# Three of six transposes set singly among the value products of an attention slot, together with a split first head and a new order in experts and MLP

## The chip, the cores and the metric

One core of one Trainium2 chip runs the whole program. The metric is the device time of that core in microseconds (us); smaller is better.

## The reference, cut to what matters

```python
attn: q, k, v (2, 8, 768, 64); bucket = sign bits of q @ proj and k @ proj (6 bits)
      scores = q @ k.T / 8, -1e9 where the buckets differ; softmax; @ v
moe:  x (1536, 512), top-1 of 8 experts with a gate: relu(x @ w1[e]) @ w2[e], w1 512x1024
mlp:  h = x @ w_in (512x2048); g = max(h, 0) + log1p(exp(-|h|)); out = g @ w_out
```
All of it is float32. The kernel gets there by splitting an operand into a rounded high part and the low rest (fp32r), so that one product becomes three.

## The kernel before, in words

Five engines have queues written out by hand, and semaphores join them; every engine runs its queue strictly in the written order. TensorE (PE) multiplies and transposes, ScalarE (ACT) copies and takes exponentials, VectorE (DVE) takes maxima and low parts, GpSimd (POOL) splits operands, SyncE (SP) issues DMAs.

**Attention** is 96 slots, one for 128 queries of one of 16 heads, 12 slots to a `body`. Slot s on PE is: 4 score products of slot s+2 (L1384), 4 value products of an older slot (`values`, L1413, into ps6), in some slots the folding of a finished output (`fold_out`, L1424, in every third slot, u % 3 == 1) or the hash of a later head (`hash_qk`, L1361, every sixth), and last the 6 transposes of the slot's probabilities (`transpose_probs`, L1390) into two halves g = 0, 1 of one PSUM tile, psA[2]. ACT copies each half to its high part (`high_pT`, L675), DVE takes the low part (`low_pT`, L956) and raises `pTl_ready[g]`; only then may PE write that half again, for the next slot. Both copies of half 0 come ahead of those of half 1. Each group of 3 slots ends a value sum; in the slot with u % 3 == 0 ACT first waits for the last of its value products and copies ps6 out (`take_oT`, L684), and only then does its `high_pT` (L694 ff., the queue of ACT, which the change leaves alone):

```python
if u % TPGR == 0 and not (first and u < TPB):
    take_oT(j * 4 + u // TPGR - 2, u // TPGR % 2)
high_pT(j, s, u, 0)
high_pT(j, s, u, 1)
```
Below, the slot with u % 3 == 0 is called the take slot, the one after it the fold slot, the third the last slot of a group.

**Start**: the first head is split by ACT and DVE as a whole (L702 to L712, L1100 to L1110), the others by POOL. SP issues 8 small moves of hash rows ahead of the load of the third head (raw, L338).

**Experts**: for each tile of 128 tokens PE does 24 products with w1 (`w1_products`), turns both halves of the hidden rows and the rows of the tile before (`turn_h`, `turn_y`: 12 transposes), and does 24 products with w2 (`w2_products`, L1589 to L1593). **MLP**: 48 steps, each 12 products with w_in (L1646), the softplus spread over ACT, DVE and POOL, 12 products with w_out (L1660 to L1662; the last two steps L1695 to L1697).

Of the kernel before, what the change touches and what calls it, by code (L numbers as in the profile page):

```python
# [13 lines left out]
P = 128  # L14
# [24 lines left out]
LAG = 2  # L39
# [15 lines left out]
def build(nc, qk, v, proj, modality_id, fold_gate, modality_bias, w1, w2, w_in, w_out, out):  # L55
    ctx = ExitStack()
    with ctx:
# [273 lines left out]
        def _(sp):  # L331
            def load_raw(i, par):
# [3 lines left out]
                if type(i) is int and i == 2:  # L336
                    sp.wait_ge(scores_done, 1)
                sp.dma_start(raw[par][:, :], qk[i]).then_inc(raw_in[par], 16)  # L338
# [32 lines left out]
            load_v(1, 1)  # L371
            sp.wait_ge(zeroed, 4)
# [13 lines left out]
            for i in range(2, HEADS):  # L386
                if i >= 4:
                    move_rows(i - 2, i % 2)
                load_raw(i, i % 2)
# [247 lines left out]
        def _(act):  # L637
# [66 lines left out]
            nc.scalar.activation(Q1[0][0:D, :], raw[0][0:D, :], ACT.Copy, scale=-SCALE).then_inc(first_high, 1)  # L704
            act.wait_ge(zeroed, 4)
            act.wait_ge(bits_ready, 1)
            for n in range(PIECES):
                nc.scalar.activation(Q2[0][D:D + ROWS, n * SHARE:(n + 1) * SHARE], bits[0][n * STRIP:n * STRIP + ROWS, :],
                                     ACT.Copy).then_inc(first_q_rows, 1)
            act.wait_ge(bits0k_ready, 1)  # L710
            for n in range(PIECES - 1):
                nc.scalar.activation(K2[0][D:D + ROWS, n * SHARE:(n + 1) * SHARE], bits[1][n * STRIP:n * STRIP + ROWS, :],  # L712
                                     ACT.Copy).then_inc(first_k_rows, 1)
            high_k(1, 1)
# [47 lines left out]
            def take_rows(g):  # L762

                for half, done, turned, ready in ((0, hA_done, tA_done, rA_ready), (1, hB_done, tB_done, rB_ready)):
                    act.wait_ge(done, g + 1)
                    act.wait_ge(turned, g - 1)
                    nc.scalar.activation(hrow[:, half * F // 2:(half + 1) * F // 2], psA[1][:, half, :], ACT.Copy).then_inc(ready, 1)
# [75 lines left out]
            for e in range(E):  # L843
# [7 lines left out]
                with nc.scalar.Fori(0 if e else 1, n_e) as i:  # L851
                    g = first + i
                    take_y(g - 1)
                    take_rows(g)
                    take_h(g, psA[2], tA_done, tB_done, g)
# [3 lines left out]
                    act.reg_alu(nxt, nxt, upto_e, ALU.min)  # L859
                    high_x(g + 1, nc.scalar.snap(nxt, min_val=0, max_val=B * S))  # L860


            def softplus(k, u):
# [4 lines left out]
                nc.scalar.activation(hexp[u][:, :], habs[u][:, :], ACT.Exp, scale=-1.0).then_inc(e_done, 1)  # L868
                act.wait_ge(e_done, k + 1)
# [23 lines left out]
            def mlp_step(k, u):  # L893

                if type(k) is int and k == 0:
                    split_wi(LAG, u)
                    softplus(k, u)
                    return
# [852 lines left out]
```

## Time and profile before

| | us |
|---|---|
| median of 3 runs (lowest, highest) | 734.33 (734.22, 736.65) |
| the profiled execution's own time | 735.5 |
| its span, first to last instruction | 733.3 |
| PE busy in it | 708.5 (97%) |
| DVE, ACT, POOL busy | 557.5, 489.1, 330.2 |
| granted TensorE clock, mean | 0.995 |

An execution is 2.2 us longer than its span; the profiled one lies 1.2 us over the median. Attention fills about the first 235 us of the span, routing and experts the time to 461, the MLP the rest. A busy PE is not a PE at its peak: the ends of matmuls are modelled and overlap, so times between starts say more than durations.

### The profile page before, as it was taken

What the parts mean: (1) busy time and instruction counts of PE and PEld (TensorE: products, weight loads), DVE (VectorE), ACT (ScalarE), POOL (GpSimd) and SP (SyncE); (2) the same over time, 40 slices, a digit from 0 to 9 for tenths busy, and PEclk for the clock granted to TensorE, in tenths of its full rate; (3) what the DMA queues carried; (4) which work ended last, traced back from release to release, by engine and by line L of the source; (5) the groups of instructions that cost most, each with busy time, mean ns of one, the idle gap of its engine ahead of it and who ended that gap; (6) DMA issues with size and microseconds to landing.
All of it is one profiled execution on the core that took longest, in us unless ns stands there. A gap on an engine that the chain in (4) does not pass through costs nothing. (4 is left out here: it accounts for less than half of the span.)

```text
span 733.3 us, 13069 instructions
## 1 busy us (share of the span) xinstructions
PE 708.5 (97%) x4017; PEld 605.7 (83%) x4017; DVE 557.5 (76%) x896; ACT 489.1 (67%) x918; POOL 330.2 (45%) x303
## 2 busy tenths in 40 slices
PE   4999999999999999999999999999999999999996
PEld 3899999999998688888888878788887888878884
DVE  7899999989997776358981362688878778887884
ACT  6788888878877646369972463666566566666662
POOL 7788688689641630000000000255545745457453
PEclk9999999999999999999999999999999999999998
DMA  3811111113162378059890000223233432234221
GB/s 124 300 50 45 53 49 49 47 51 136 36 233 102 102 235 296 34 188 346 323 348 0 0 29 0 58 91 110 86 100 94 152 105 95 86 94 165 86 85 58
DMA packets 40530, 85.05 MB, mean 116 GB/s; under 512 B 5584, under 2 KB 9840, under 8 KB 40496
## 3 DMA queue, kind: packets, MB, share of 16 engines
q1 hardware_dynamic: 37776, 77.01, 31.2%
q0 software_dynamic: 2000, 6.98, 2.9%
q10 hardware_dynamic: 720, 0.64, 0.3%
q8 instruction: 17, 0.28, 0.2%
q14 instruction: 17, 0.14, 0.1%
HBM read 76.82 MB, written 6.68 MB: 114 GB/s over the span
## 5 line engine op out<-in xcount | busy, mean ns | idle before, releaser
L603 POOL TENSOR_TENSOR hres<-hexp,hres 128x512 f32<-128x512 f32 x46 | 59.6, 1296 | 304.5 <-DVE hres L1282 304.4
L675 ACT ACTIVATE pTh<-psA 128x384 fp32r<-128x384 f32 x192 | 83.8, 490 | 38.6 <-PE psA L1390 37.1
L956 DVE TENSOR_TENSOR pTl<-psA,pTh 128x384 fp32r<-128x384 f32 x192 | 97.9, 551 | 11.9 <-ACT pTh L675 10.4
L1384 PE MATMUL psA<-K,Q 128*128 128x384 f32 x384 | 91.8, 362 | 3.3 <-ACT K L712 1.4
L949 DVE TENSOR_SCALAR_CACHE_REDUCE psA<-psA 128x768 f32<-128x768 f32 x96 | 91.7, 956 | 3.0 <-PE psA L1384 3.0
L659 ACT ACTIVATE probs<-psA,negmax 128x768 f32<-128x768 f32 x96 | 87.3, 910 | 2.5 <-DVE psA L949 2.5
L1230 DVE TENSOR_TENSOR wil<-rawi,wih 128x512 fp32r<-128x512 f32 x48 | 78.0, 1628 | 6.7 <-ACT wih L794 6.7
L866 ACT ACTIVATE habs<-psA 128x512 f32<-128x512 f32 x48 | 28.7, 597 | 76.8 <-PE psA L1646 76.8
L1214 DVE SCALAR_TENSOR_TENSOR hTl<-psA,hTh 128x512 fp32r<-128x512 f32 x32 | 21.4, 686 | 73.3 <-ACT hTh L774 72.9
L606 POOL TENSOR_TENSOR hsum<-hsum,hres 128x512 f32<-128x512 f32 x46 | 69.6, 1513 | 8.9 <-POOL hres L603 8.9
L1660 PE MATMUL psA<-woh,sh 128*128 128x512 f32 x184 | 72.1, 392 | 0.7 <-DVE sl L1299 0.7
L1662 PE MATMUL psA<-woh,sl 128*128 128x512 f32 x184 | 71.6, 389 | 0.0
L1661 PE MATMUL psA<-wol,sh 128*128 128x512 f32 x184 | 71.6, 389 | 0.0
L1384 PEld LDWEIGHTS psA<-K,Q 128*128 128x128 f32 x384 | 63.8, 192 | 4.9 <-issue 4.5
L1390 PEld LDWEIGHTS psA<-ident_r,probs_bits 128*128 128x128 f32 x576 | 59.3, 144 | 7.9 <-ACT probs L659 4.0
L1390 PE MATMUL psA<-ident_r,probs_bits 128*128 128x128 f32 x576 | 64.8, 248 | 0.6 <-DVE pTl L956 0.6
L1413 PE MATMUL ps<-pTh,vhl 128*128 128x384 f32 x186 | 62.8, 338 | 0.1
L1413 PE MATMUL ps<-pTl,vhl 128*128 128x384 f32 x186 | 62.5, 336 | 0.0
L1299 DVE TENSOR_TENSOR sl<-hsum,sh 128x512 fp32r<-128x512 f32 x47 | 53.5, 1138 | 1.8 <-ACT sh L880 1.8
L1646 PE MATMUL psA<-x2h,wih 128*128 128x512 f32 x192 | 51.7, 391 | 0.8 <-DVE hsum L1290 0.7
L1589 PE MATMUL ps<-w2h,hTh 128*128 128x512 f32 x128 | 51.7, 404 | 0.0
L1646 PE MATMUL psA<-x2l,wih 128*128 128x512 f32 x192 | 51.4, 389 | 0.0
(244 smaller groups left out, 1643.8 us busy)
## 6 DMA issues: line engine op xcount, KB each, us to landing
w2s<-in_moe_w SPq DMA_DIRECT2D x9, 2048.0 KB, 10.5
w1s<-in_moe_w SPq DMA_DIRECT2D x9, 2048.0 KB, 9.7
rawi<-in_moe_w_in SPq DMA_DIRECT2D x48, 256.0 KB, 2.7
rawo<-in_moe_w_out SPq DMA_DIRECT2D x48, 256.0 KB, 2.7
raw<-in_qk SPq DMA_DIRECT2D x16, 384.0 KB, 3.0
vs<-in_v SPq DMA_DIRECT2D x16, 192.0 KB, 2.4
x_rows<-X SPq DMA_DIRECT2D x1, 1728.0 KB, 6.4
x_rows<-X SPq DMA_DIRECT2D x1, 1512.0 KB, 5.5
```

What stands on the lines that cost most here:

```text
L659: nc.scalar.activation(probs[u % 2][:, :].rearrange("p (a n) -> p a n", a=2), psA[u % 2][:, :, 0:HALF], ACT.Exp, bias=negmax[:, u % 4:u % ...
L675: nc.scalar.activation(pTh[u // TPGR % 2][:, g * TPH:(g + 1) * TPH, u % TPGR * P:(u % TPGR + 1) * P], psA[2][:, g, 0:HALF].rearrange("p (t ...
L949: V.tensor_scalar(psA[u % 2][:, :, 0:HALF], psA[u % 2][:, :, 0:HALF], PENALTY, PENALTY, ALU.min, ALU.min, accum_out=negmax[:, u % 4:u % 4 ...
L956: V.tensor_tensor(pTl[u // TPGR % 2][:, g * TPH:(g + 1) * TPH, cols], psA[2][:, g, 0:HALF].rearrange("p (t n) -> p t n", t=TPH), pTh[u // ...
L1230: V.tensor_tensor(wil[u][:, :, :], rawi[u][:, :, :], wih[u][:, :, :].bitcast(F32), ALU.subtract).then_inc(wi_split, 1)
L1384: last = T.matmul(psA[u % 2][:, h, 0:HALF], qs[par][:, cols], ks[par][:, h * HALF:(h + 1) * HALF], start=start, stop=not start)
L1390: return T.transpose(out.bitcast(F32R), rows_bits, ident_r[:, :])
L1413: last = T.matmul(last_ps if type(G) is int and G == PAIRS - 1 else ps6[:, 0:COLS], vhl[gm // 2 % 2][:, kt, :], p[gm % 2][:, kt, :], start ...
L1646: last = T.matmul(hps[u], w[u][:, d, :], x[:, d, g * GTOK:(g + 1) * GTOK], start=first, stop=(w is wil and d == DC - 1))
L1660: T.matmul(acc[t], sh[u][:, cols], woh[u][:, :], start=first, stop=False)
L1661: T.matmul(acc[t], sh[u][:, cols], wol[u][:, :], start=False, stop=False)
L1662: last = T.matmul(acc[t], sl[u][:, cols], woh[u][:, :], start=False, stop=final)
```

## The change

- Attention: the first three transposes of a slot go among the value products: V V T V T V T, then fold or hash, then the other three.
- Start: the first head's queries are split and scaled in two halves; the load of the third head is issued ahead of the 8 row moves; PE does 11 products of constants into psA[2] that nothing reads (`spare`).
- Experts: the last two w1 products of a tile come after the transposes of half 0 and of y; the transposes of half 1 come after the first four w2 products; ACT and DVE take the halves in that order.
- MLP: PE waits for high parts first and for low parts where they are used; the softplus of steps 0, 1 and the last ones are ordered anew on ACT and DVE.

The core of the diff:

```diff
-                    if not (first and u < 4):
-                        values(j * 4 + (u - 4) // TPGR, (u - 4) // TPGR % 4, (u - 4) % TPGR)
+                    if first and u < 4:
+                        for kt in range(TPH):
+                            turn_probs(s, u, kt)
+                    else:
+                        G, gm, part = j * 4 + (u - 4) // TPGR, (u - 4) // TPGR % 4, (u - 4) % TPGR
+                        if part == 0:
+                            values_wait(G, gm)
+                        value(G, gm, 2 * part, pTh)
+                        value(G, gm, 2 * part, pTl)
+                        turn_probs(s, u, 0)
+                        value(G, gm, 2 * part + 1, pTh)
+                        turn_probs(s, u, 1)
+                        value(G, gm, 2 * part + 1, pTl)
+                        turn_probs(s, u, 2)
...
-                    transpose_probs(s, u)
+                    for kt in range(TPH, TPB):
+                        turn_probs(s, u, kt)
...
+            def turn_probs(s, u, kt):
+
+                g, t = kt // TPH, kt % TPH
+                if kt == 0:
+                    pe.wait_ge(exp_done, s + 1)
+                if t == 0 and not (type(s) is int and s == 0):
+                    pe.wait_ge(pTl_ready[g], s)
...
+            load_raw(2, 0)
             sp.wait_ge(zeroed, 4)
             move_rows(1, 1)
...
+            spare(7)
             pe.wait_ge(proj_ready, 1)
             hash_qk(0, 0)
...
+            spare(2)
             hash_qk(1, 1)
+            spare(2)
...
-                    w1_products(e, g)
+                    pe.wait_ge(xl_ready, g - 1)
+                    for part in range(3):
+                        w1_products(e, 0, part)
+                    for part in range(2):
+                        w1_products(e, 1, part)
+                    w1_products(e, 1, 2, range(0, 2))
                     turn_h(g, 0)
                     turn_y(g - 1)
-                    turn_h(g, 1)
-                    w2_products(e, g)
+                    w1_products(e, 1, 2, range(2, DC))
+                    w2_products(e, g, turning=True)
...
-                pe.wait_ge(wi_split, k + 1)
+                pe.wait_ge(wih_ready, k + 1)
...
-                pe.wait_ge(s_ready, k + 1)
+                pe.wait_ge(sh_ready, k + 1)
```

PE in a take slot and the beginning of the fold slot behind it, before (K and Q are the operands of scores, pTh, pTl and vhl those of values, probs_bits those of transposes):

```order
L1413 MATMUL ps<-pTh_93,vhl_91 128x384
L1413 MATMUL ps<-pTl_81,vhl_91 128x384
L1390 MATMUL psA<-ident_r,probs_bits_97 128x128 [waits pTl_ready0,exp_done]
L1390 MATMUL psA<-ident_r,probs_bits_97 128x128 x2
L1390 MATMUL psA<-ident_r,probs_bits_97 128x128 [waits pTl_ready1]
L1390 MATMUL psA<-ident_r,probs_bits_97 128x128 x2
L1384 MATMUL psA<-K_1_88,Q_1_84 128x384 [waits exp_done]
L1384 MATMUL psA<-K_1_88,Q_1_84 128x384
L1384 MATMUL psA<-K_1_90,Q_1_86 128x384 x2
L1413 MATMUL ps<-pTh_94,vhl_91 128x384 [waits pTl_ready0,pTl_ready1,oT_ready,v_split]
L1413 MATMUL ps<-pTl_82,vhl_91 128x384
L1413 MATMUL ps<-pTh_94,vhl_91 128x384
```

and now, from the last value product of the take slot on:

```order
L1439 MATMUL ps<-pTl_81,vhl_91 128x384
L1416 MATMUL psA<-ident_r,probs_bits_97 128x128
L1416 MATMUL psA<-ident_r,probs_bits_97 128x128 [waits pTl_ready1]
L1416 MATMUL psA<-ident_r,probs_bits_97 128x128 x2
L1410 MATMUL psA<-K_1_88,Q_1_84 128x384 [waits exp_done]
L1410 MATMUL psA<-K_1_88,Q_1_84 128x384
L1410 MATMUL psA<-K_1_90,Q_1_86 128x384 x2
L1439 MATMUL ps<-pTh_94,vhl_91 128x384 [waits pTl_ready0,pTl_ready1,oT_ready,v_split]
L1439 MATMUL ps<-pTl_82,vhl_91 128x384
L1416 MATMUL psA<-ident_r,probs_bits_98 128x128 [waits pTl_ready0,exp_done]
L1439 MATMUL ps<-pTh_94,vhl_91 128x384
L1416 MATMUL psA<-ident_r,probs_bits_98 128x128
```
The first transpose of the fold slot, with its wait for pTl_ready0, has moved up from behind the fold (six fp32 passes) to behind two value products, and two value products and the fold now stand behind that wait.

PE in the middle of an expert's tile (xth, xtl: the tile's rows; hrow, yrow: rows to be turned), before:

```order
L1569 MATMUL psA<-w1l_51,xth 128x512 [waits w1_split]
L1569 MATMUL psA<-w1l_51,xth 128x512 x3
L1390 MATMUL psA<-ident_r,hrow_bits 128x128 [waits rA_ready]
L1390 MATMUL psA<-ident_r,hrow_bits 128x128 x3
L1390 MATMUL ps<-ident_r,yrow_bits 128x128 [waits x2_ready,y_ready]
L1390 MATMUL ps<-ident_r,yrow_bits 128x128 x3
L1390 MATMUL psA<-ident_r,hrow_bits 128x128 [waits rB_ready]
L1390 MATMUL psA<-ident_r,hrow_bits 128x128 x3
L1589 MATMUL ps<-w2h,hTh 128x512 [waits w2_split,hAh_ready]
L1590 MATMUL ps<-w2l_55,hTh 128x512
```

and now:

```order
L1416 MATMUL psA<-ident_r,hrow_bits 128x128 [waits rA_ready]
L1416 MATMUL psA<-ident_r,hrow_bits 128x128 x3
L1416 MATMUL ps<-ident_r,yrow_bits 128x128 [waits x2_ready,y_ready]
L1416 MATMUL ps<-ident_r,yrow_bits 128x128 x3
L1623 MATMUL psA<-w1l_52,xth 128x512 [waits w1_split]
L1623 MATMUL psA<-w1l_52,xth 128x512
L1644 MATMUL ps<-w2h,hTh 128x512 [waits w2_split,hAh_ready]
L1645 MATMUL ps<-w2l_56,hTh 128x512
L1644 MATMUL ps<-w2h,hTh 128x512
L1645 MATMUL ps<-w2l_56,hTh 128x512
L1416 MATMUL psA<-ident_r,hrow_bits 128x128 [waits rB_ready]
L1416 MATMUL psA<-ident_r,hrow_bits 128x128 x3
```
The twelve transposes in one block have become a block of eight and one of four, with six products between them.

## Rows read from the trace of the kernel before

**Rows 1.** Windows: busy time (count) of PE, PEld, DVE, ACT, POOL, clock, DMA share, GB/s
```profile
50.00:100.00 50.00, 50.00 (x382) 47.82 (x381) 46.18 (x104) 41.71 (x101) 39.86 (x35) 1.00 0.15 46
```
**Rows 2.** Timeline of PE, take slot and fold slot: start, duration, engine, line, operation
```profile
102.61 0.33 PE L1413 MATMUL ps<-pTh,vhl 128*128 128x384 f32 x1
...
103.13 0.33 PE L1413 MATMUL ps<-pTl,vhl 128*128 128x384 f32 x1
103.30 0.62 PE L1390 MATMUL psA<-ident_r,probs_bits 128*128 128x128 f32 x6
103.78 0.96 PE L1384 MATMUL psA<-K,Q 128*128 128x384 f32 x4
104.57 0.33 PE L1413 MATMUL ps<-pTh,vhl 128*128 128x384 f32 x1
...
105.85 0.69 PE L1390 MATMUL psA<-ident_r,probs_bits 128*128 128x128 f32 x6
```
**Rows 3.** Timeline of weight loads, four windows of 0.01 to 0.02 us
```profile
103.39 0.14 PEld L1390 LDWEIGHTS psA<-ident_r,probs_bits 128*128 128x128 f32 x1
...
103.63 0.14 PEld L1390 LDWEIGHTS psA<-ident_r,probs_bits 128*128 128x128 f32 x1
...
103.77 0.19 PEld L1384 LDWEIGHTS psA<-K,Q 128*128 128x128 f32 x1
...
103.88 0.19 PEld L1384 LDWEIGHTS psA<-K,Q 128*128 128x128 f32 x1
```
**Rows 4.** Timeline of ACT and DVE in the take slot, and the page's groups of two lines
```profile
103.58 0.49 ACT L684 ACTIVATE oT<-ps 128x384 f32<-128x384 f32 x1
...
103.96 0.87 ACT L675 ACTIVATE pTh<-psA 128x384 fp32r<-128x384 f32 x2
...
104.48 1.02 DVE L956 TENSOR_TENSOR pTl<-psA,pTh 128x384 fp32r<-128x384 f32 x2 [0.23 <-ACT pTh L675]
...
L956 DVE TENSOR_TENSOR pTl<-psA,pTh 128x384 fp32r<-128x384 f32 x192 | 97.9, 551 | 11.9 <-ACT pTh L675 10.4
```
**Rows 5.** Timeline, a slot with one tiny product (L1440) between values and transposes
```profile
191.28 0.94 PE L1384 MATMUL psA<-K,Q 128*128 128x384 f32 x4
...
192.77 0.18 PE L1440 MATMUL ps<-sums,ones_b 128*128 128x8 bf16 x1
...
193.33 0.93 PE L1384 MATMUL psA<-K,Q 128*128 128x384 f32 x4
```
**Rows 6.** Timeline of the start, and the windows view with the granted clock (third number from the end)
```profile
17.04 1.80 POOL L508 TENSOR_TENSOR K<-raw,K 64x768 fp32r<-64x768 f32 x1 [0.28 <-POOL K L503]
...
19.06 0.67 PE L1361 MATMUL ps<-raw,hashc 128*32 128x192 f32 x8 [1.91 <-DMA raw<-in_qk]
...
20.00:21.00 1.00, 1.00 (x8) 1.00 (x7) 0.41 (x2) 0.67 (x2) 1.00 (x1) 0.50 0.91 240
...
22.59 0.48 PE L1384 MATMUL psA<-K,Q 128*128 128x384 f32 x1
```
**Rows 7.** Timeline of an expert's tile, and the page's group of its second layer
```profile
329.83 0.46 PE L1390 MATMUL psA<-ident_r,hrow_bits 128*128 128x128 f32 x4
...
330.68 0.40 PEld L1390 LDWEIGHTS psA<-ident_r,hrow_bits 128*128 128x128 f32 x4 [0.19 <-ACT hrow L767]
...
331.51 0.40 PE L1590 MATMUL ps<-w2l,hTh 128*128 128x512 f32 x1
...
L1589 PE MATMUL ps<-w2h,hTh 128*128 128x512 f32 x128 | 51.7, 404 | 0.0
```
**Rows 8.** Waits of PE: who waited for whom, us in total, times, longest
```profile
PE psA L1646 <- DVE hsum L1290: 0.7, 1, 0.7
PE psA L1695 <- DVE sl L1299: 0.7, 1, 0.7
PE psA L1660 <- DVE sl L1299: 0.7, 1, 0.7
```

More of the change, by code:

```diff
@@ L868, in softplus @@
                 nc.scalar.activation(hexp[u][:, :], habs[u][:, :], ACT.Exp, scale=-1.0).then_inc(e_done, 1)
+                if between:
+                    high(k - 1, 1 - u)
                 act.wait_ge(e_done, k + 1)
@@ L925, in _ @@
                 split_wo(k, k % 2)
-            for k in range(STEPS - 2, STEPS):
                 high(k, k % 2)
@@ L1207, in take_xT, with low_h @@
                 V.tensor_copy(xT[:, :, n * P:(n + 1) * P], turn[n % 2].rearrange("p (c n) -> p c n", c=DC)).then_inc(xT_ready, 1)
-            def low_h(g, ps):
-                for half, high, ready in ((0, hAh_ready, hA_ready), (1, hBh_ready, hB_ready)):
+            def low_h(g, ps, halves=(0, 1)):
+                for half in halves:
+                    high, ready = ((hAh_ready, hA_ready), (hBh_ready, hB_ready))[half]
                     fs = slice(half * FC // 2, (half + 1) * FC // 2)
@@ L1290, in softplus @@
                 V.scalar_tensor_tensor(hsum[u][:, :], hps[u], 0.0, hlog[u][:, :], ALU.max, ALU.add).then_inc(sum_done, 1)
+                if ends and not k:
+                    dve.wait_ge(u_done, k + 1)
+                    V.tensor_tensor(hres[u][:, :], hexp[u][:, :], hres[u][:, :], ALU.subtract).then_inc(c_done, 1)
                 if ends:
@@ L1343, in _ @@
                 split_wo(k, k % 2)
-            for k in range(STEPS - 2, STEPS):
                 low(k, k % 2)
@@ new lines, in values_wait, with value @@
+            def values_wait(G, gm):
+                pe.wait_ge(v_split, (G - gm % 2) // 2 + 1 if type(G) is int else (G - gm) // 2 + gm // 2 + 1)
+                if not (type(G) is int and G in (0, PAIRS - 1)):
+                    pe.wait_ge(oT_ready, G)
+                pe.wait_ge(pTl_ready[0], G * TPGR + TPGR)
+                pe.wait_ge(pTl_ready[1], G * TPGR + TPGR)
+            def value(G, gm, kt, p):
+                product = T.matmul(last_ps if type(G) is int and G == PAIRS - 1 else ps6[:, 0:COLS], vhl[gm // 2 % 2][:, kt, :],
+                                   p[gm % 2][:, kt, :], start=(kt == 0 and p is pTh), stop=(kt == TPB - 1 and p is pTl))
+                if kt == TPB - 1 and p is pTl:
+                    product.then_inc(pv_done, 1)
@@ L1415, in values @@
-                if part == TPGR - 1:
-                    last.then_inc(pv_done, 1)
+                    values_wait(G, gm)
+                for kt in range(part * 2, part * 2 + 2):
+                    value(G, gm, kt, pTh)
+                    value(G, gm, kt, pTl)
             def fold_out(G, gm, i):
@@ L1465, in body, with spare @@
                         hash_qk(i + 2, 1 - par)
-                    transpose_probs(s, u)
+                    for kt in range(TPH, TPB):
+                        turn_probs(s, u, kt)
+            def spare(times):
+                for n in range(times):
+                    T.matmul(psA[2][:, n % 2, :], ones_b[:, :], ones_b[:, :].unsqueeze(1).broadcast_to([P, 4, P]), start=True, stop=True)
+            pe.wait_ge(consts, 4)
+            spare(7)
             pe.wait_ge(proj_ready, 1)
```

144 lines of the change are left out of this document (79 added, 65 removed).

## The prediction

> **What bounds the kernel now.** I first read the table of busy times: PE is busy for 97% of the span, so the question is what PE's own order costs, and which waits a new order brings. The windows by stage say the same of attention: in 50 us of it PE is busy for 50.00, DVE for 46.18 and ACT for 41.71 [rows 1]. Those two engines are close behind, so a chain over them can end a wait of PE. I then read PE's timeline of two slots. Products of 384 columns start every 0.17 us: from the first to the fourth value product it is 103.13 - 102.61 = 0.52 for three [rows 2]. From the first value product of one slot to that of the next it is 104.57 - 102.61 = 1.96, eight such products (8 x 0.173 = 1.38) and six transposes, which so cost 0.58 together. No row there names a wait.
>
> What a transpose costs is its weight load. Loads of transposes start 0.08 apart ((103.63 - 103.39) / 3), and the first ordinary loads behind them 0.11 apart (103.88 - 103.77) [rows 3]. A load passes unseen only while a long product streams ahead of it. Behind something short it is seen in full. So six transposes are five seen loads of 0.08, one ordinary load of 0.11 for the score product behind them, and 0.07 left over: 0.58. A slot with one tiny product between values and transposes took 193.33 - 191.28 = 2.05 from score to score [rows 5], against 1.96 for the plain slot: whatever short thing follows a product makes the next load seen.
>
> **Part 1, attention, the weight loads.** Each slot from the fifth on has V V T V T V T, then the other three. Two transposes now have a value product behind them, whose ordinary load of 0.11 is seen; in the block each would have shown 0.08. That is +0.06 a slot. In the fold slot the third transpose has the fold behind it and shows another ordinary load: +0.09. A group of three slots so costs 0.06 + 0.09 + 0.06 = 0.21 more, and there are 30 groups with a take slot (slots 6 to 93 in threes; 192 half-copies in 96 slots [rows 4]): **+6.3 us**. From below: a single transpose costs only its stream, a third of a 384-column product, 0.06, which makes a group 0.14 cheaper, -4.2 in all. From above: the left-over 0.07 belongs to every switch back to a product, of which there are seven more a group, +14.7 on top.
>
> **Part 2, attention, the wait that moves up.** The first transpose of a slot overwrites half 0 of the transposed probabilities, so it waits for DVE's low part of the slot before. In the fold slot that chain is longest, since ACT must first copy out the value sum of the take slot, which ends with the take slot's fourth value product. The chain, from the start of that product: 0.33 its duration, 0.12 to the start of ACT's copy (103.13 + 0.33 = 103.46, copy at 103.58), 0.38 to the high part (103.96), 0.52 to the low part (104.48), 0.55 the low part of one half, 0.12 for the release of PE, as between PE and ACT: 2.02 us [rows 2, 4]. DVE was idle for 0.23 ahead of it, waiting for ACT, so this chain, and not DVE's load, sets the time. Before, the transpose came at 105.85, which is 2.72 after that product; 0.70 of slack. Now PE has between them only the fourth value product 0.17, the transposes three to six with the load behind them 0.42 (3 x 0.08 + 0.11 + 0.07), four scores 0.69 and two value products 0.35: 1.63. The difference, **0.39 us, is a wait in each of 30 fold slots: +11.7 us**. Behind the waiting transpose stand, in PE's queue, two value products, the fold and three transposes, none of which needs what it waits for. Nothing gives it back: PE is the bound, so a hole in PE lengthens the group. In the slots behind, the first three transposes come earlier than the fold, and the chain has time; from the last slot of a group into a take slot there is no copy of a sum in the chain, and it fits within some 0.05. Bounds: no wait at all, if the release is quicker and ACT starts earlier than I read, and 0.5 a group, if the two single transposes delay the fourth product further.
>
> In the last two slots no scores lie between, so the same wait is up to 0.69 longer: **+0.5 us**, between 0 and 0.7.
>
> **Part 3, start.** SP issues the third head's load ahead of eight moves, so PE no longer waits 1.91 for it, nor runs the slots behind at a granted clock of 0.50, its lower level of 1.2 GHz, which the trace shows right after that wait [rows 6]. The load itself now waits for the first scores and both halves of the first head; the moves behind it on SP start as late as before, within the 0.4 us of one issue. The scores of the second head began at 22.59. They need POOL's split, which ends at 17.04 + 1.80 = 18.84 and which nothing here makes earlier. So 3.7 is the most that can be won, and what is late next is POOL; the spare products and the half head bring the slots ahead of it forward and end in that same wait. I take **-3.0**, since PE idles ahead of it and may get the low clock once more; bounds -3.7 and -1.0. The 11 spare products lie where PE waits for its first data and cost nothing; were they in the way, each is about 0.4 at the low clock, and only the last four could be.
>
> **Part 4, experts.** From the first transpose to the second product with w2 it is 331.51 - 329.83 = 1.68, less one product of 0.23: 1.45 for twelve transposes, with a wait of 0.19 for ACT's rows in it [rows 7]. As a block of eight and one of four they need (7 + 3) x 0.08 + 2 x 0.11 = 1.02 if nothing waits, at best -0.43. If only the named wait goes and the second switch costs 0.04, it is -0.15. ACT now has the rows of the second half in time only just: two steps of about 0.5 each stand ahead of them, beside 4 + 2 products of 0.23. I take -0.30 for each of 16 tiles (128 products of one kind, 8 a tile [rows 7]): **-4.8**, bounds -6.9 and -2.4.
>
> **Part 5, MLP.** Three waits of PE of 0.7 each, at steps 0 to 2 and at the end, are the only ones [rows 8], and each is followed by a first product that runs on late by about 0.1. The new order takes a DVE addition out of the first, and lets PE start on high parts in the other two. **-2.0** of 2.4; from above -1.0. The steps between have no waits and stay.
>
> **Sum.** +6.3 + 11.7 + 0.5 - 3.0 - 4.8 - 2.0 = **+8.7 us**. The profiled execution took 735.5 (span 733.3 and 2.2 around it) and would take 744.2; it lay 1.2 over the median of the runs, 734.33, so I predict **743.0**.
>
> **The Trainium skill against the trace.** The trace shows one load at a time, beginning as the matmul ahead of it begins: the third load of the block starts at 103.39, 0.09 into the block, though a product of 0.17 had streamed ahead of the block [rows 3]. The Trainium skill (TensorE: Matmul & The Clock Gate, Back-to-back issue gap) says instead that a stream of loads and matmuls is paced by both together through a window of 64 instructions, in which loads are pulled ahead. By that rule the slot's loads would vanish under its eight products, and the term of part 1 would be -4.2 and not +6.3. The rows speak against it, and it is the second and the third rival below.
>
> **Rivals.**
> - **No wait in the fold slot, the other side.** If the chain of part 2 ends within 1.63 us, only loads are paid: 6.3 - 9.8 = -3.5, **730.8**, no slower. It decides at 0.39 us of chain: ACT would have to take the high part ahead of the copy, or PE be released at once. For it: the copies overlap on ACT, and I add six intervals of one instance. Against it: ACT's queue is in order and unchanged, and DVE's idle 0.23 shows that the chain is the live one. 0.14.
> - **Loads run ahead, the wait stays.** A group costs -0.14 + 0.39 = +0.25, 7.5 in all: 7.5 + 0.5 - 9.8 = -1.8, **732.5**. Rows 3 and 5 are against it. 0.13.
> - **Loads run ahead and nothing waits.** -4.2 - 9.8 = -14.0, **720.3**. It needs both; 0.04.
> - **Each switch costs the left-over too.** +14.7 over the forecast, less what of it falls into the wait (the two switches ahead of the fourth product do not): about **755**. 0.08.
>
> **How the numbers follow.** The forecast has 0.56, its own range 738 to 748 from the bounds of parts 3 to 5 (about 3 either way) and of the wait; 0.05 is left for sizes that no case has. What a measurement can tell from no change is 0.5%, 3.7 us, so faster is below 730.7 and slower above 738.0. Slower: 0.92 x 0.56 for the forecast, 0.08 for the last rival, 0.02: 0.62. The same: 0.13, half of the 0.14 of the first rival, 0.03 from the forecast's edge: 0.23. Faster: the other half, 0.04, and the rest: 0.15. The range is **730 to 749**: it takes in the first two rivals and leaves out the third, the last and some of the edges, about 0.2.
>
> **What would show it.** In the changed profile: PE waiting for pTl some 30 times, about 0.4 each, in fold slots; from first value product to first value product 2.02 in a slot without a wait against 1.96; scores of the second head near 19; a tile's twelve transposes near 1.15 and no wait for hrow; the three MLP waits gone or below 0.4. If PE shows no wait for pTl, part 2 is wrong, and with it the sign; if the plain slot is below 1.96, part 1 is.

## The result, and the profile after

The changed kernel takes **749.17 us** (median of 6 runs, 747.51 to 752.56), the kernel before 734.65 beside it (6 runs, 733.32 to 736.65): ratio **1.0201**, 95% interval 1.0183 to 1.0219. The forecast was 743.0 with a range of 730 to 749, so the median lies 0.17 above the range. The direction was right, the size was not: +14.5 us instead of +8.7. The profiled execution took 747.51, its span is 745.7.

Busy times, first groups of the page, and waits of PE in the changed kernel:

```profile
PE 720.4 (97%) x4028; PEld 599.1 (80%) x4028; DVE 561.1 (75%) x897; ACT 494.3 (66%) x919; POOL 329.8 (44%) x303
```
```profile
L1416 PE MATMUL psA<-ident_r,probs_bits 128*128 128x128 f32 x576 | 96.5, 238 | 9.7 <-DVE pTl L966 9.7
L1644 PE MATMUL ps<-w2h,hTh 128*128 128x512 f32 x128 | 52.4, 409 | 0.0
```
```profile
PE psA L1416 <- DVE pTl L966: 9.7, 33, 1.4
...
PE psA L1410 <- DMA K<-bits: 1.3, 1, 1.3
...
PE psA L1728 <- DVE sl L1317: 1.0, 1, 1.0
```

The transposes (L1416) now wait 9.7 us for DVE's low part, in 33 places. Another line is new and was in no forecast: one wait of 1.3 for `K<-bits`, the hash rows of the third head that SP moves by DMA. The waits in the lists below are PE's idle time before an instruction; a wait worked out from starts, as next, is longer, since the modelled end of the product ahead reaches into it. In the windows view PE is now busy for 48.46 of the 50 us that were full before [rows 1]:

```profile
50.00:100.00 50.00, 48.46 (x348) 42.88 (x348) 42.73 (x95) 39.17 (x91) 36.09 (x32) 1.00 0.16 45
```

Timeline of PE, a take slot's end and the fold slot behind it, the stretch that answers to [rows 2]:

```profile
99.66 0.34 PE L1439 MATMUL ps<-pTl,vhl 128*128 128x384 f32 x1
99.92 0.26 PE L1416 MATMUL psA<-ident_r,probs_bits 128*128 128x128 f32 x1
100.01 0.41 PE L1439 MATMUL ps<-pTh,vhl 128*128 128x384 f32 x1
100.25 0.22 PE L1416 MATMUL psA<-ident_r,probs_bits 128*128 128x128 f32 x1
100.31 0.39 PE L1439 MATMUL ps<-pTl,vhl 128*128 128x384 f32 x1
100.54 0.46 PE L1416 MATMUL psA<-ident_r,probs_bits 128*128 128x128 f32 x4
100.83 0.94 PE L1410 MATMUL psA<-K,Q 128*128 128x384 f32 x4
101.61 0.35 PE L1439 MATMUL ps<-pTh,vhl 128*128 128x384 f32 x1
101.80 0.34 PE L1439 MATMUL ps<-pTl,vhl 128*128 128x384 f32 x1
102.43 0.25 PE L1416 MATMUL psA<-ident_r,probs_bits 128*128 128x128 f32 x1 [0.29 <-DVE pTl L966]
```

And ACT and DVE in it, the chain of [rows 4]:

```profile
100.82 0.49 ACT L687 ACTIVATE oT<-ps 128x384 f32<-128x384 f32 x1 [0.38 <-PE ps L1439]
101.20 0.87 ACT L678 ACTIVATE pTh<-psA 128x384 fp32r<-128x384 f32 x2
```
```profile
101.72 1.02 DVE L966 TENSOR_TENSOR pTl<-psA,pTh 128x384 fp32r<-128x384 f32 x2 [0.56 <-ACT pTh L678]
```

The chain is the one of the forecast, link by link: the last value product from 100.31 to 100.70, the copy of the sum at 100.82, the high part at 101.20, the low part at 101.72 and two halves of it in 1.02. The transpose starts at 102.43, **2.12 after that product** where the forecast had 2.02. Without the wait it would have come 0.17 after the product of 101.80, at 101.98. So the wait is **0.45** in this slot, and another 0.03 goes because the product behind the lone transpose starts 0.09 after it (102.52) rather than 0.06 as without a wait. This slot is at the long end. Worked out in the same way for the 24 fold slots from 41 to 217 us, the wait is 0.32 to 0.48, **0.40 on average**, where the forecast had 0.39. Further down one fold slot waits much longer, because the low part stands behind a piece of the routing on DVE:

```profile
221.28 1.73 DVE L1061 TENSOR_TENSOR later<-iota_t 128x36 f32<-128x36 f32 x1
...
223.63 0.25 PE L1416 MATMUL psA<-ident_r,probs_bits 128*128 128x128 f32 x1 [1.36 <-DVE pTl L966]
```

Stage by stage, from the two timelines (us of the span):

| mark (its start) | before | after | longer since the mark above |
|---|---|---|---|
| second head's first score product | 22.59 | 18.56 | -4.0 |
| attention's last value product | 236.56 | 254.51 | +22.0 |
| experts' first product | 274.95 | 291.60 | -1.3 |
| MLP's first product | 461.05 | 474.65 | -3.1 |
| end | 733.3 | 745.7 | -1.2 |

The -1.3 between attention and experts is none of the change's: the two experiments that keep that stage of before (e2, e11) take 37.0 to 37.1 there too, as the changed kernel does (291.60 - 254.51 = 37.1), and only the profiled execution of before took 38.4. It is probably the 1.2 by which that execution lay over its median. All marks are read from one execution of each kernel.

### The profile page after: what moved, and what is told of

Its sections match the earlier page's. It is cut to its first block and busy times, and to the rows that moved or that the text cites. A ratio compares the mean times of both kernels' runs of the same rounds, so it can differ in the third digit from the quotient of the medians.

```text
span 745.7 us, 13094 instructions
## 1 busy us (share of the span) xinstructions
PE 720.4 (97%) x4028; PEld 599.1 (80%) x4028; DVE 561.1 (75%) x897; ACT 494.3 (66%) x919; POOL 329.8 (44%) x303
## 5 line engine op out<-in xcount | busy, mean ns | idle before, releaser
L678 ACT ACTIVATE pTh<-psA 128x384 fp32r<-128x384 f32 x192 | 88.7, 491 | 43.8 <-PE psA L1416 43.7
L1416 PE MATMUL psA<-ident_r,probs_bits 128*128 128x128 f32 x576 | 96.5, 238 | 9.7 <-DVE pTl L966 9.7
L1416 PEld LDWEIGHTS psA<-ident_r,probs_bits 128*128 128x128 f32 x576 | 71.1, 143 | 30.1 <-issue 25.7
L1410 PE MATMUL psA<-K,Q 128*128 128x384 f32 x384 | 89.4, 354 | 3.4 <-ACT probs L662 1.6
L1439 PE MATMUL ps<-pTh,vhl 128*128 128x384 f32 x186 | 69.3, 373 | 0.3 <-issue 0.3
L1439 PE MATMUL ps<-pTl,vhl 128*128 128x384 f32 x186 | 67.8, 364 | 0.0
L1410 PEld LDWEIGHTS psA<-K,Q 128*128 128x128 f32 x384 | 62.2, 188 | 4.3 <-issue 4.3
L776 ACT ACTIVATE hrow<-psA 128x512 f32<-128x512 f32 x30 | 17.8, 595 | 55.1 <-PE psA L1623 55.1
L1644 PE MATMUL ps<-w2h,hTh 128*128 128x512 f32 x128 | 52.4, 409 | 0.0
```

Source lines behind the costliest of these rows:

```text
L678: nc.scalar.activation(pTh[u // TPGR % 2][:, g * TPH:(g + 1) * TPH, u % TPGR * P:(u % TPGR + 1) * P], psA[2][:, g, 0:HALF].rearrange("p (t ...
L1410: last = T.matmul(psA[u % 2][:, h, 0:HALF], qs[par][:, cols], ks[par][:, h * HALF:(h + 1) * HALF], start=start, stop=not start)
L1416: return T.transpose(out.bitcast(F32R), rows_bits, ident_r[:, :])
L1439: product = T.matmul(last_ps if type(G) is int and G == PAIRS - 1 else ps6[:, 0:COLS], vhl[gm // 2 % 2][:, kt, :], p[gm % 2][:, kt, :], st ...
```

## The experiments

In all kernels of the experiments, the tile number on which each engine's expert loops wait is held at 1 or more by one added register maximum for each engine and expert. e0 is the changed kernel with that alone. Times are medians; "before" ran beside them at 734.8 to 735.4.

The edits are shown in short: V1 to V4 are a slot's value products, T0 to T5 its transposes. Slot lengths, from one slot's first score product to the next slot's, are means over slots 12 to 83, which are 24 groups of three, without slot 63, which is told of at the end.

### e0: control

> The changed kernel, with one register operation more per engine and expert that holds a tile number at 1 or above. Both theories: the time of the changed kernel, 749.2 within 2 us, and its stages within 0.5 us (scores of the second head at 18.6, last value product at 254.5, MLP at 474.7).

748.31 (747.51 to 749.5), ratio 1.0189 (1.0167 to 1.0211); waits of the transposes 9.6 in 32. The hold costs nothing that shows.

### e1: attention's old order in the changed kernel

```diff
-    V1 V2 T0 V3 T1 V4 T2
+    V1 V2 V3 V4
 (fold, or hash products)
-    T3 T4 T5
+    T0 T1 T2 T3 T4 T5
```

> Only attention's order on TensorE goes back (four value products, fold or hash, six transposes); start, experts and MLP stay new. Theory A (the single transposes show ordinary weight loads, and the first transpose of the fold slot waits for the chain over ACT and DVE): attention from the second head's scores to the last value product falls from 235.9 to 214.0 us, the waits for pTl go, and the time is 727 (725 to 729), so 0.99 of before. Theory B (attention is slower because of something else in the change, the new start or the shifted DMAs): attention keeps more than 5 of its 22 us, and the time stays over 732.

730.86 (729.95 to 732.21), ratio 0.9946 (0.9928 to 0.9963). Attention's new order thus costs 17.5 against e0, and everything else together gains. But 730.86 is 4 over what was expected, above the range of 725 to 729, and the waits say where it is:

```profile
PE psA L1413 <- DMA K<-bits: 5.1, 1, 5.1
...
PE psA L1419 <- DVE pTl L969: 1.2, 3, 0.5
```

PE reaches the third head's scores at 31.45 (36.50 less the wait of 5.05) and gets their rows at 36.50. The windows around the wait (us, PE, PEld, DVE, ACT and POOL busy, granted clock, DMA share, GB/s):

```profile
28.00:32.00 4.00, 3.44 (x31) 2.71 (x29) 3.59 (x9) 3.20 (x9) 3.86 (x2) 1.00 1.00 335
32.00:36.00 4.00, 0.00 (x0) 0.00 (x0) 0.95 (x2) 1.15 (x3) 3.63 (x6) 0.85 0.54 168
36.00:40.00 4.00, 3.50 (x13) 3.54 (x13) 1.03 (x2) 0.00 (x0) 3.49 (x4) 0.50 0.08 17
```

Behind the hole the granted clock is 0.50, the lower level of 1.2 GHz: a wait of 5.1 us costs more than 5.1.

### e2: attention's new order alone, in the kernel before

> The kernel before with attention's new order on TensorE alone. Theory A: before plus 22 us, 756.5 (754 to 759), with some 30 waits for pTl of 0.3 each. Theory B: below 750, since what makes attention slow lies in the rest of the change.

754.79 (754.09 to 756.41), ratio 1.0278 (1.0255 to 1.0301): +19.6 over the 735.24 of before in that set. Transposes wait 8.9 in 30. The order costs about the same on either base. In the trace the stretch from the second head's first score product (21.48) to attention's last value product (257.10) is 235.6 long, against 235.9 in the changed kernel and 214.0 before. e1's 17.5 is smaller because its longer DMA wait takes back part of the gain. e2 has a wait for `K<-bits` too, of 1.1 up to 36.68, although PE comes to these rows when it did before (35.57 against 35.68) and SP issues them at the same time. So with the old start the rows can be late as well; only the traced execution of before did not show it.

### e3: two blocks of three, none of them single

```diff
-    V1 V2 T0 V3 T1 V4 T2
+    V1 V2 V3 V4 T0 T1 T2
```

> The change, but the first three transposes stand as a block behind the four value products and ahead of fold or hash. Theory A: no single transposes, and from the fourth value product of the take slot to the first transpose of the fold slot PE now has 0.17 + 0.58 + 0.69 + 0.69 = 2.13 us of work against a chain of 2.02, so no waits or waits under 0.1; only the fold's first load is shown: a fold slot of 2.62 to 2.65, a plain slot of 1.95, the time within 2 us of the kernel with the block of six (727 to 729). Rival C (it is enough that the first three come ahead of the fold to make PE wait, whatever stands between the value products): fold slots over 2.85 and a time over 733.

730.23 (728.5 to 731.99), ratio 0.9936 (0.9916 to 0.9957), above the expected 727 to 729, with a `K<-bits` wait of 2.7 in it. The slots are as expected: a fold slot takes 2.61, and between 40 and 200 us the transposes wait once, for 0.2. So splitting the block is free. What costs is the placing of transposes between value products. e3 takes away both the seen loads and the wait at once, so it does not say which of the two; e4, e5 and e9 go into that.

### e4: the fold slot keeps its block

```diff
     late = u % TPGR == 1
-    T0, T1, T2 singly among the value products
+    not where late: there T0 to T5 behind the fold
```

> The change, but the fold slots (u % 3 == 1) keep their six transposes as one block at the end, as before; the other two kinds of slot place three of them singly. Theory (two separate costs: single transposes in a stream of products cost about 0.06 us a slot in the plain and the take slot, and the fold slot's +0.58 is a wait for the chain product, copies, low part): the wait of L1416 for pTl, 9.6 in 32 in the control, falls to 1 or 2 us, the fold slot returns to 2.6 us, the other two stay 0.05 to 0.06 longer than in the block of six, so 730.9 + 30 x 0.12 = 734.5, with the third head's DMA wait loose by 2: 732 to 737. Rival (the single transposes themselves carry nearly all of it, the wait only shows where the time is noticed): above 740.

741.49 (741.14 to 743.41), ratio 1.0088 (1.0070 to 1.0106): the rival's number, above 740. Its reason does not follow, though. The fold slot is nearly back (2.61 against 2.59), but the wait is not gone, it has moved one slot on:

```profile
PE psA L1419 <- DVE pTl L969: 5.5, 15, 0.7
```
```profile
132.44 0.87 ACT L681 ACTIVATE pTh<-psA 128x384 fp32r<-128x384 f32 x2 [0.43 <-PE psA L1419]
...
132.81 0.38 DVE L983 TENSOR_TENSOR X<-ps,inv 128x216 f32<-128x216 f32 x1
133.11 1.01 DVE L969 TENSOR_TENSOR pTl<-psA,pTh 128x384 fp32r<-128x384 f32 x2
...
133.44 0.34 PE L1442 MATMUL ps<-pTl,vhl 128*128 128x384 f32 x1
133.80 0.25 PE L1419 MATMUL psA<-ident_r,probs_bits 128*128 128x128 f32 x1
```

A transpose behind only two value products leaves the chain of high and low part little time. With no copy of a sum in it the chain just fits in the changed kernel; here the late block and DVE's X (0.38) come ahead of it, and the transpose is at 133.80 where 133.61 (0.17 behind the product of 133.44) was possible. The slots with hash products, half of those behind fold slots, go from 2.61 to 2.97 (medians of 12). The expectation had taken the wait for a property of the fold slot alone.

### e5: the copy of the sum between the two high parts

```diff
-    take_oT(...); high_pT(j, s, u, 0)
+    high_pT(j, s, u, 0); take_oT(...)
     high_pT(j, s, u, 1)
```

> The change, but ScalarE copies a finished value sum (oT) in the take slot between the two high copies of the turned probabilities, not ahead of both. Nothing else moves. Theory (the fold slot's wait is the end of a chain on ScalarE and VectorE that begins with that copy of 0.38 us): the first high copy is done 0.38 us earlier, so the low part also, and the wait of 0.38 at the fold slot's first transpose goes in all but a few slots: 748.3 - 30 x 0.38 = 737 (735 to 740). The next value sum's first product may wait a little for oT; if it waits as long as was gained, 745 or more, and the wait of L1439 or of the take slot's product for oT must appear in its place. Rival (the wait comes from VectorE alone, or the extra time is TensorE's own): within 1 of 748.3, with the pTl wait still at 9 us.

748.09 (747.7 to 750.89), ratio 1.0190 (1.0162 to 1.0218): nothing against e0. The case named last under the theory came true, the wait changed its place:

```profile
132.54 0.49 ACT L681 ACTIVATE pTh<-psA 128x384 fp32r<-128x384 f32 x1 [0.45 <-PE psA L1419]
...
132.93 0.48 ACT L690 ACTIVATE oT<-ps 128x384 f32<-128x384 f32 x1
...
133.07 0.56 DVE L969 TENSOR_TENSOR pTl<-psA,pTh 128x384 fp32r<-128x384 f32 x1 [0.25 <-ACT pTh L681]
...
133.62 0.19 PEld L1442 LDWEIGHTS ps<-pTh,vhl 128*128 128x128 f32 x1 [0.52 <-DVE pTl L969]
133.66 0.41 PE L1442 MATMUL ps<-pTh,vhl 128*128 128x384 f32 x1 [0.23 <-DVE pTl L969]
...
133.91 0.34 PE L1442 MATMUL ps<-pTl,vhl 128*128 128x384 f32 x1
134.08 0.22 PE L1419 MATMUL psA<-ident_r,probs_bits 128*128 128x128 f32 x1
```

The first transpose no longer waits (0.17 behind the product of 133.91), but the first product of the new sum does: in the code it waits for the old sum to be copied. The profile names DVE's low part, but that ends at 133.63 (133.07 + 0.56), when the product's own load has begun (133.62), and by the code this product reads older low parts. The copy ends at 133.41, is what had moved, and is what the product waits for. A fold slot of e5 is nearly as long as one of e0 (3.10 and 3.14). ACT has two pieces of work for PE at the end of a take slot, and PE waits for whichever is second.

### e9: in take slots the value products first

```diff
 where part == 2 (take slot):
-    V1 V2 T0 V3 T1 V4 T2
+    V1 V2 V3 V4 T0 T1 T2
```

> The change, but in the take slot (u % 3 == 0) the four value products come first and the first three transposes behind them; the plain last slot and the fold slot keep single transposes. Theory (the fold slot's wait arises because two single transposes push the take slot's last value product 0.23 later and up against the block's transposes, so that ScalarE's copy of the sum begins only when the turned probabilities wait for it as well): the copy starts earlier, the first high copy is no longer behind it, and the fold slot falls from 3.14 to at most 2.85 us, the pTl waits from 9.6 to under 3: 748.3 - 0.35 x 31 = 737.5 (735 to 740). Rival (single transposes cost TensorE the time wherever they stand; putting the sum's copy later moved nothing in the earlier run because of this): within 2 of 748.3, fold slot still 3.1.

742.55 (740.78 to 744.06), ratio 1.0106 (1.0082 to 1.0131): 5.8 less than e0, in between. Timeline of the take slot's end and the fold slot:

```profile
120.39 0.62 PE L1419 MATMUL psA<-ident_r,probs_bits 128*128 128x128 f32 x6
120.59 0.49 ACT L690 ACTIVATE oT<-ps 128x384 f32<-128x384 f32 x1
...
120.98 0.87 ACT L681 ACTIVATE pTh<-psA 128x384 fp32r<-128x384 f32 x2
...
121.49 1.02 DVE L969 TENSOR_TENSOR pTl<-psA,pTh 128x384 fp32r<-128x384 f32 x2 [0.36 <-ACT pTh L681]
...
121.80 0.34 PE L1442 MATMUL ps<-pTl,vhl 128*128 128x384 f32 x1
122.20 0.25 PE L1419 MATMUL psA<-ident_r,probs_bits 128*128 128x128 f32 x1
```

The copy starts 0.38 after the take slot's last value product (120.21 to 120.59), where it was 0.51 in the changed kernel (100.31 to 100.82), and PE has 0.10 more work in between (1.77 against 1.67, since all three transposes now stand there). The wait in the slot shown is 122.20 - 121.98 = 0.22, half of the 0.45 above; on average it is 0.25 against 0.40. The fold slot is 2.96 on average, 0.37 over the block of six: 0.25 wait, 0.03 for the product right behind the waiting transpose, and **0.09 left for the loads of single transposes**, which is the forecast's number. The expectation had at most 2.85. The take slot went from 2.05 to 1.94. So wait and loads both cost, and the wait is the larger part.

### Where the DMA wait comes from: e6, e7, e11, e12

SP issues 4 MB of the first expert's weights (16.53 and 22.65 in the changed kernel) ahead of the third head's row moves (23.18 to 29.25). In these four only the two loads are issued later:

```diff
-    if i < 4:
-        (load_w2, load_w1)[i % 2](0)
+    if i == 5:
+        load_w2(0)
+    if i == 7:
+        load_w1(0)
```

e6 is e1 with it:

> The kernel with attention in its old order (block of six) and all else of the change, measured at 730.86, but the 2 MB loads of the first expert's two weights are issued with the fifth and the seventh head, not ahead of the third head's row moves. Theory (the row moves queue behind those 4 MB on the DMA engines, and the new start brings TensorE to them 4 us earlier than before, so it waits 5.1 us there): the wait of L1413 for K<-bits goes, and the kernel comes to 726.5 (725 to 728.5). Rival (the row moves are late because of their own 24 issues of SP, 6 us of them, begun when the bits are ready): the wait stays, and the time is within 1 of 730.9.

**725.14** (724.77 to 725.2), ratio 0.9867 (0.9850 to 0.9885), 5.7 less than e1. No line for `K<-bits` is left among the waits, and the windows are full at a granted clock of 1.00:

```profile
28.00:32.00 4.00, 4.00 (x35) 3.41 (x34) 3.58 (x9) 3.20 (x9) 3.88 (x2) 1.00 0.30 63
32.00:36.00 4.00, 4.00 (x32) 3.96 (x32) 3.77 (x8) 3.25 (x9) 3.63 (x6) 1.00 0.29 98
```

e7 is e3 with it:

> The kernel with three transposes in a block behind the four value products and three at the slot's end (measured at 730.23, with a DMA wait of 2.7 in its profile), and the two weight loads with the fifth and the seventh head. Theory: the wait goes, 727.3 (726 to 729). Attention's order alone (block of six or two blocks of three) makes no difference over 1 us, so this and the block of six with late loads are equal within 1. Rival as there: within 1 of 730.2.

725.69 (725.41 to 726.48), ratio 0.9878 (0.9860 to 0.9896): 4.5 less than e3, 0.3 under the expected range, and 0.55 from e6, which is too little to tell from nothing. One block or two makes no difference that shows.

e11 is the kernel before with it:

> The kernel before with nothing but the two weight loads of the first expert issued with the fifth and the seventh head. In its profile TensorE has no wait for the third head's row moves, but one of 1.9 for that head's own load and a granted clock of 0.66 in 20 to 24 us. Theory (the DMA wait exists only with the new start): within 1 of the kernel before, 734.8 (733.8 to 735.8). Rival (the loads crowd the start in both): faster by 2 or more.

733.32 (732.72 to 734.26), ratio 0.9976 (0.9962 to 0.9991): 1.4 less, a little more than the theory allowed and less than the rival had. PE waits 1.2 in two places for the third head's own load, not 1.9 in one, and the granted clock in 20 to 24 us is 1.00, not the 0.66 that was expected. So issuing the loads later is worth 1.4 us with the old start, and with the new one 4.5 to 5.7 in blocks. Where the 1.4 comes from no trace shows. It need not be the third head's own load, since e2, which keeps the early loads, also waits little there (0.9 in two) at a granted clock of 1.00; a wait for the rows as in e2 is a candidate.

e12 is the changed kernel with it:

> The change as it is (single transposes in all slots), with only the two 2 MB weight loads issued with the fifth and the seventh head. Theory (a part of the changed kernel's time, and most of its spread from 747.5 to 752.6, is TensorE's wait for the third head's row moves and the lower granted clock behind it): the wait of 1.3 to 1.9 goes, nothing else changes, the fold slot stays at 3.14 to 3.18; median 745.0 (744.2 to 746), all runs within 1.5 of each other. Rival (the median of 749.2 comes from attention's waits varying from run to run): 747.5 or more, with a spread of 3 or more as before.

746.25 (746.13 to 748.0), ratio 1.0134 (1.0111 to 1.0157). The `K<-bits` wait is gone and the fold slot is unchanged at 3.14. It is 2.1 under e0 and 2.9 under the changed kernel's median, half way between theory (745.0) and rival (747.5), and 0.25 over the theory's range. Three of its four runs lie within 0.14 of each other, the fourth, the profiled one, is 1.7 longer, at 748.0. Its trace has 1.5 of those 1.7 in another place: behind the long wait for the low part near 222 us, which the changed kernel has too, the clock falls to its lower level, and the slot after it takes 3.52 in place of 2.00.

```profile
224.00:226.00 2.00, 2.00 (x11) 2.00 (x10) 1.49 (x6) 1.46 (x4) 0.00 (x0) 0.58 1.00 412
```
The changed kernel's profiled execution has the same hole at a clock of 1.00. Its own runs go the same way: 747.51 with a mean clock of 0.998, 752.56 with 0.993. Whether the longer ones had a longer DMA wait, as e1 (0.993, wait 5.1), or a fall of the clock as here, is not shown, since only one execution of each kernel was traced.

### e8: without the spare products

```diff
-    spare(7)
     hash_qk(0, 0)
-    spare(2)
     hash_qk(1, 1)
-    spare(2)
```

> The fastest kernel so far (attention's old order, all else of the change, the two weight loads later; 725.14) without the 11 products of ones before and between the first hash products. They compute nothing that is read. Forecast of the prediction: they cost nothing. Theory A (they only fill a hole): 725.1 (724.5 to 726), the second head's scores within 0.3 of 18.34. Theory B (they keep the granted clock at its upper level where PE would otherwise idle, as the kernel before shows 0.66 in 20 to 24 us): a stretch below 1.00 appears in the first 24 us, the second head's scores come 0.5 to 2 us later, and the time is 726 to 727.

727.06 (726.52 to 727.69), ratio 0.9890 (0.9867 to 0.9913): 1.9 more than e6. The second head's scores start at 20.32 instead of 18.34, 2.0 later. Timeline of e8, then of e6:

```profile
12.10 1.62 PE L1415 MATMUL psA<-K,Q 128*128 128x384 f32 x4 [1.00 <-ACT probs L667]
...
16.30 0.94 PE L1415 MATMUL psA<-K,Q 128*128 128x384 f32 x4
```
```profile
7.91 1.65 PE L1415 MATMUL psA<-K,Q 128*128 128x384 f32 x8 [0.85 <-DVE Q L1127]
11.13 0.94 PE L1415 MATMUL psA<-K,Q 128*128 128x384 f32 x4 [1.57 <-ACT probs L667]
```

Without the spare products four scores take 1.62 until 16 us (the first eight 2.90), and 0.94 from there on. With them the first eight take 1.65, and the next four 0.94. The size is theory B's; the stretch below 1.00 that it named is not in the windows view, which reads 1.00 in both. The clock records in the trace explain that: the first one of e8 is the upper level from 16.2 us on, the first one of e6 the upper level from 4.0, and ahead of its first record the view reads 1.00. With the spare products TensorE is at its full pace from the first score on.

### e10: the expert tiles' old order

```diff
-    w1 half 1, third part in two pieces around turn_h(0), turn_y
-    turn_h(1) behind the fourth w2 product
+    w1 products; turn_h(0); turn_y; turn_h(1); w2 products
 (ACT and DVE as before too)
```

> The fastest kernel so far (725.14) with the order of the expert tiles of before, on TensorE, ScalarE and VectorE. The prediction's term was 0.30 us a tile for 16 tiles, 4.8; the stage times of the changed kernel say 3.1. Expected by the stage times: the experts' stage 185.8 to 186.1 long as before, against 182.8, and 728.2 (727.4 to 729.2). By the prediction's term: 729.9. If the stage's gain is lost again in the MLP: 725 to 726.

728.59 (728.3 to 728.67), ratio 0.9910 (0.9888 to 0.9932). As expected from the stage times (728.2, range 727.4 to 729.2). The new order of the tiles is worth **3.45**, 0.22 a tile.

## What the prediction had right, and the step that failed

With the runs beside the terms of the forecast (us):

| term | forecast | measured | from |
|---|---|---|---|
| parts 1 and 2, attention | +18.5 | +21.1 | e12 - e6 = 746.25 - 725.14 |
| part 3, start | -3.0 | -4.0 | stage table |
| part 3, the wait for the third head's rows | 0 | +2.1 to +2.9 | e0 - e12, changed kernel - e12 |
| part 4, experts | -4.8 | -3.45 | e10 - e6 |
| part 5, MLP | -2.0 | -1.2 | stage table |
| sum | +8.7 | +14.5 to +15.4 | measured +14.5 |

No single term carries the miss of 5.8: attention gives 2.6 of it, the wait for the rows 2.1 to 2.9, experts 1.35 and MLP 0.8, and the start took back 1.0.

**Part 3, start: the failing step.** The forecast asked what is late once the start is faster, answered "what is late next is POOL", and stopped there. It put the wait for the third head's rows at nothing, by not having such a term. What it said of the moves right behind the third head's load holds: they start at 9.72 against 9.55. But PE reaches the third head's scores at 32.70 (34.04 less the wait of 1.34) where it was 35.68 before, 3.0 earlier, and in e1 4.2 earlier. The moves of that head's rows are issued only 0.7 earlier (23.18 against 23.90), and their data pass the DMA engines behind 4 MB. e6, e7 and e12 take the wait away by issuing the 4 MB later. The changed kernel without it is e12, at 746.25, inside the forecast's range. No row of the waits named these moves in the traced execution of before; the timeline of SP did, and so did the DMA share (1.06 and 1.02 in 24 to 32 us of the kernel before).

The bound of 3.7 for the start was also a little tight, since POOL's split, which "nothing here makes earlier", ends at 16.55 + 1.83 = 18.38 and not at 18.84:

```profile
16.55 1.83 POOL L511 TENSOR_TENSOR K<-raw,K 64x768 fp32r<-64x768 f32 x1 [0.28 <-POOL K L506]
18.56 0.93 PE L1410 MATMUL psA<-K,Q 128*128 128x384 f32 x4
```

**Part 2, the wait in the fold slot: right in mechanism, place and price.** It is in the waits (9.7 in 33), it has the chain that the forecast wrote down, e1 and e3 remove it with the order that causes it, and its mean of 0.40 is the forecast's 0.39. In the slot shown above the chain is 2.12 long and not 2.02, because the last value product lasts 0.39, with a transpose ahead of it, and DVE's release reaches the transpose after 0.15, not 0.12. PE's own work in between is 1.67, not 1.63.

**Part 1, the loads: right.** The fold slot went from 2.59 to 3.14, which is 0.55: 0.40 wait, 0.03 behind it and 0.12 for loads (0.09 in e9) against 0.09. Last slots are longer by 0.03 and take slots behind a hash slot, which do not wait, by 0.04, against 0.06 each. The rule of the Trainium skill that the forecast weighed (TensorE: Matmul & The Clock Gate, Back-to-back issue gap: loads pulled ahead through a window) would, as the forecast read it, have made this term -4.2. The trace decides against that here: across a single transpose the products start 0.30 apart (100.01 to 100.31) against 0.17 without one, so the transpose costs 0.13 there, more than the 0.10 that it cost in a block of six (0.58 / 6).

**The 2.6 that attention costs more than forecast.** A take slot behind a plain last slot waits too, 0.08 (99.92 where 99.83 was possible), and is 0.16 longer. The forecast had seen this place, said that the chain "fits within some 0.05", and counted nothing. With it the mean take slot is 0.10 longer, and a group of three costs 0.55 + 0.03 + 0.10 = 0.68, where the forecast had 0.60. Slots 6 to 92, 29 whole groups, so give 19.7. The two slots ahead of them give 0.3, and the stretch behind them 1.3, where the forecast had 0.5. Together these are 21.3, against the 21.1. Two single events cancel each other: the long wait behind DVE's routing costs 1.1, and a wait of PE for POOL behind slot 63 of the kernel before,

```profile
159.40 0.97 PE L1384 MATMUL psA<-K,Q 128*128 128x384 f32 x4 [0.92 <-POOL K L508]
```
is gone, because PE comes there later.

**The spare products** were said to cost nothing, which is true. That they gain 1.9 (e8 against e6) was not in the forecast: it had them and the half head "end in that same wait" for POOL. PE has no wait for POOL there, neither in the changed kernel nor in e8 (8 to 40 us). The second head's scores come right behind the transposes ahead of them, so a faster slot counts in full.

**Part 4, experts: the size was too large.** The measured 0.22 a tile lies inside the forecast's bounds, and 0.30 was a value chosen between them. The mean of the group of L1644 is 409 ns against 404 [rows 7], and in the changed tile a product behind a set of transposes still starts late,

```profile
347.35 0.47 PE L1416 MATMUL psA<-ident_r,hrow_bits 128*128 128x128 f32 x4
347.65 0.47 PE L1644 MATMUL ps<-w2h,hTh 128*128 128x512 f32 x1
347.96 0.40 PE L1645 MATMUL ps<-w2l,hTh 128*128 128x512 f32 x1
```

0.31 from one product to the next instead of 0.23. A second set of transposes shows such a load once more, 0.08 a tile. That this is the difference of 0.30 and 0.22 is likely and not shown.

**Part 5, MLP: the size was too large.** The three waits of 0.7 [rows 8] have become one of 1.0, so 1.1 of the 1.2 gained. The forecast took 2.0, having all three waits below 0.4; its upper bound of -1.0 was near.

**The rivals.** The first (no wait in the fold slot) is excluded by the waits. The two with loads pulled ahead are excluded by the 0.13 of a single transpose, where they need 0.06. The upper one had 755 for a left-over of 0.07 at every switch; a take slot with single transposes and no wait is 0.04 longer, so that cost is not there.

## What to carry to other kernels

On a full TensorE a short product set singly between long ones costs more than in a block (0.13 against 0.10 here). That was the small part, 0.2 of the 0.68 that a group lost. The larger part was a wait: an instruction that waits for a chain over other engines had been moved up, ahead of work that does not need it. So add up the chain and PE's own work ahead of the new place, for every kind of slot, before moving it. Here 0.70 us of slack became a wait in every third slot, and moving the copy (e5) or keeping one block (e4) only moved the wait. When a start is made faster, follow every transfer that the next two stages need, also those that nobody waits for in the profile: two loads issued later gave 5.7 us, more than the whole new order of the experts (3.45), and the best kernel of this study, e6 at **725.14 us against 734.81 before**, has all of the change but the single transposes.

## What was not expected of the hardware

- In e8 the granted clock reads 1.00 up to 16 us, while four score products take 1.62, as long as at the granted 0.50 in e1 (36.50, 1.62). The trace has no clock record before 16.2 us, and the view shows 1.00 for such a stretch. At the start of a program the length of a known product tells the pace, and the clock column does not. The Trainium skill (TensorE: Matmul & The Clock Gate, Part 1) has an idle TensorE start at 1.2 GHz, and this run agrees with it. In a caveat the same part calls the clock events of a trace unreliable; here the first record and the change of the products' length fall together, so this run gives no case of that.
- A hole of 5.1 us in PE (e1) brought a granted clock of 0.50 in the 4 us behind it, a hole of 1.3 none (28 to 40 us of the changed kernel: 1.00). Between them it went either way: the clock fell behind 1.9 (e5) and 2.7 (e3) and not behind 1.7 (e0) and 2.2 (e9), and behind the same wait of 1.4 near 222 us it fell in the profiled execution of e12 and not in that of the changed kernel.
- Nine-KB row moves issued behind 4 MB held PE by 1.3 to 5.1 us in the changed kernel, e0, e1, e3, e4, e5 and e9, which issue them in the same order. The wait is the least steady number in this study. In e1, the longest, SP's issue of the second 2 MB took 1.40 and not 0.43, and the last move was issued by 30.47 in place of 29.25.
